# Start of an attention and expert kernel: cumulative sums of both batches in place, copied q rows, gate split in steps

### What does this kernel compute?

```python
def _attn_ref(q, k, v, s):
    scores = scale * np.matmul(q, k.transpose(0, 1, 3, 2))
    s_pos = np.maximum(s, 0.0)
    cum = np.cumsum(s_pos, axis=-1)
    bias = -(cum[:, :, :, None] - cum[:, :, None, :])
    scores = np.where(causal, -1000000000.0, scores + np.minimum(bias, 0.0))
    scores = scores - np.max(scores, axis=-1, keepdims=True)
    attn = np.exp(scores)
    attn = attn / (np.sum(attn, axis=-1, keepdims=True) + 1e-09)
    return np.matmul(attn, v).astype(np.float32)
...
    # _moe_ref: the two largest of logits + log1p(exp(x @ w_noise)) * noise
            h = np.maximum(x[mask] @ w1[e], 0.0)
            out[mask] += top2_w[mask, k, None] * (h @ w2[e])
...
    # _moe2_ref: all experts, P normalized over rows and columns 8 times
        h = np.maximum(x @ w1[e], 0.0)
        out += P[:, e:e + 1] * (h @ w2[e])
```

### What does the change do?

The sums of both batches of head 0 are made in place: the row of s is loaded twice, to 32 partitions for each batch, ScalarE makes the positive part (VectorE did), VectorE makes the high and low rows with a sign and a selector for each row, and ScalarE copies those of the second batch; no DMA is left in this for head 0. Head 1's sums come straight from the high and low tiles by four small DMAs, not through memory. Of the constant q rows, those of slot 0 are still made by ScalarE, those of slot 1 by GpSimd, and those of slot 2 are copied by two DMAs. From head 2 on the second raw k load is issued ahead of q's, and the third v load behind the doubling of k. There are five warm-up products of 256 columns for three of 512, and all later ones have 128 columns. A small copy (rinv) moves behind the first row maxima, and the gate split is done one operation at a step, at steps 57 to 59 and 62 to 64.

```diff
--- before.py
+++ after.py
@@ -154,6 +154,7 @@
         ident_r = sb("ident_r", [P, P], F32R, where=attn)
         row_ones = sb("row_ones", [P, 1], where=attn)
         row_sign = sb("row_sign", [P, 1], where=attn)
+        row_low = sb("row_low", [P, 1], where=attn)
         attn.close()
 
         raw2 = sb("raw2", [P, FC, DM], where=lists_)
@@ -202,13 +203,14 @@
                      y_out.rearrange("p t d -> p (t d)")[0:2 * E, 0:N]]
 
         s_loaded = sem("s_loaded")
+        s_positive = sem("s_positive")
+        rows_copied = sem("rows_copied")
         cum_summed = sem("cum_summed")
         cum_high = sem("cum_high")
         first_rows = sem("first_rows")
         cum_stored = sem("cum_stored")
         cum_low = sem("cum_low")
         ident_rounded = sem("ident_rounded")
-        q_rows_clear = sem("q_rows_clear")
         q_rows_ready = sem("q_rows_ready")
         k_again = [sem(f"k_again{w}") for w in range(RAW_RING)]
         q_loaded = [sem(f"q_loaded{w}") for w in range(RAW_RING)]
@@ -222,7 +224,7 @@
         k_high = sem("k_high")
         low = sem("low")
         const_ready = sem("const_ready")
-        aug_ready = sem("aug_ready")
+        rows_filled = sem("rows_filled")
         rough_ready = sem("rough_ready")
         max_ready = sem("max_ready")
         pad_ready = sem("pad_ready")
@@ -370,7 +372,7 @@
         TAIL_AT = ST * (HD + 1)
         ROUGH_AHEAD, SCORES_AHEAD = 13, 4
 
-        WARM_UPS = 3
+        WARM_UPS = 5
         WARM_TOP2, WARM_RANKS, WARM_GATHER, WARM_BACK = 27, 4, 6, 29
         WARM_TURN = (3, 3, 5)
         GATE_BLOCKS = (NB - 1, NB)
@@ -381,12 +383,13 @@
         LOW_COLS = N // LOW_CHUNKS
         LOWS = 2 * LOW_CHUNKS
         HIGH_AHEAD, LOW_AHEAD = 19, 14
-        W1_LOW_AT, EARLY_AT, GATES_AT = ALL - 4 * DC, ALL - ST, 60
+        W1_LOW_AT, EARLY_AT, GATES_AT = ALL - 4 * DC, ALL - ST, (57, 58, 59, 62, 63, 64)
         EARLY = ST
-        FIRST_ROWS = 32
+        BATCH_ROWS = 32
+        FIRST_ROWS = B * BATCH_ROWS
         CUM_END = FIRST_ROWS + G
         CUM_ROWS = slice(FIRST_ROWS, CUM_END)
-        SECOND_LATER, LAST_ROWS_AT = 2, 4
+        SECOND_LATER = 2
         FIRST_LOWS = (0, 1, 4, 5, 2, 3, 6, 7)
         SECOND_HEAD = {-8: (1, 1, 0), -7: (1, 1, 1), -3: (1, 0, 0), -2: (1, 0, 1)}
 
@@ -442,7 +445,7 @@
 
         @block.sync
         def _(sp):
-            sp.dma_start(cum_s[0:FIRST_ROWS, :], s[0:1, :].to_broadcast([FIRST_ROWS, S])).then_inc(s_loaded, 16)
+            sp.dma_start(cum_s[0:BATCH_ROWS, :], s[0:1, :].to_broadcast([BATCH_ROWS, S])).then_inc(s_loaded, 16)
 
             cum_rows = x_dram[0:2 * H * N // DM].rearrange("a (c d) -> (a c) d", d=P).rearrange("(g x) d -> g (x d)", g=G).rearrange(
                 "g (r s) -> g r s", r=2)
@@ -450,8 +453,11 @@
             def load_raw(h):
                 w = h % RAW_RING
                 sp.dma_start(k_raw[0:HD, w, :], kT[h]).then_inc(k_loaded[w], 16)
+                if h >= 2:
+                    sp.dma_start(k_raw[HD:P, w, :], kT[h]).then_inc(k_again[w], 16)
                 sp.dma_start(q_raw[:, w, :], qT[h]).then_inc(q_loaded[w], 16)
-                sp.dma_start(k_raw[HD:P, w, :], kT[h]).then_inc(k_again[w], 16)
+                if h < 2:
+                    sp.dma_start(k_raw[HD:P, w, :], kT[h]).then_inc(k_again[w], 16)
 
             def load_v(h):
                 w = h % V_RING
@@ -460,15 +466,19 @@
 
             def load_cum(h):
                 w = h % HEADS_RING
-                if h < HEADS_RING:
-                    sp.wait_ge(aug_ready, 2 + h)
-                if h == 1:
+                if h == 2:
+                    sp.wait_ge(rows_filled, 4)
                     sp.wait_ge(cum_stored, 32)
                 sp.dma_start(k_top[w][HD:HD + 2, :].rearrange("r (b s) -> r b s", b=B).bitcast(F32),
                              cum_rows[h * B:(h + 1) * B].rearrange("b r s -> r b s")).then_inc(cum_loaded[w], 16)
 
-            def second_cum(row, part):
-                sp.dma_start(k_top[0][row:row + 1, S:N].bitcast(F32), part[FIRST_ROWS + 1:FIRST_ROWS + 2, :].bitcast(F32)).then_inc(cum_loaded[0], 16)
+            def second_head_cum(row, part):
+                for b in range(B):
+                    at = FIRST_ROWS + B + b
+                    sp.dma_start(k_top[1][row:row + 1, b * S:(b + 1) * S].bitcast(F32), part[at:at + 1, :].bitcast(F32)).then_inc(cum_loaded[1], 16)
+
+            def copy_rows(to, constant):
+                sp.dma_start(to, constant).then_inc(rows_copied, 16)
 
             def double_k(h):
                 w = h % HEADS_RING
@@ -482,21 +492,23 @@
             load_raw(0)
             load_raw(1)
             sp.wait_ge(cum_high, 1)
-            sp.wait_ge(aug_ready, 2)
-            second_cum(HD, cum_h)
+            sp.wait_ge(rows_filled, 3)
+            second_head_cum(HD, cum_h)
             sp.dma_start(cum_rows[:, 0, :], cum_h[CUM_ROWS, :].bitcast(F32)).then_inc(cum_stored, 16)
             sp.wait_ge(cum_low, 1)
-            second_cum(HD + 1, cum_l)
+            second_head_cum(HD + 1, cum_l)
             sp.dma_start(cum_rows[:, 1, :], cum_l[CUM_ROWS, :].bitcast(F32)).then_inc(cum_stored, 16)
+            double_q(0)
             load_v(0)
-            double_q(0)
-            load_cum(1)
             double_q(1)
             sp.wait_ge(low, LOWS)
             load_raw(2)
+            load_v(1)
+            sp.wait_ge(q_rows_ready, 2)
+            copy_rows(q_top[2][HD:ROWS_ROUGH, :].bitcast(F32), q_top[1][HD:ROWS_ROUGH, :].bitcast(F32))
+            copy_rows(q_top[2][ROWS_ROUGH:P, :].rearrange("p (b s) -> p b s", b=B).bitcast(F32),
+                      zeros_g[0:P - ROWS_ROUGH, :].unsqueeze(1).to_broadcast([P - ROWS_ROUGH, B, S]))
             load_cum(2)
-            load_v(1)
-            load_v(2)
             for h in range(2, H):
                 if h >= HEADS_RING:
                     sp.wait_ge(scores_ready, HEAD * (h - HEADS_RING + 1))
@@ -508,6 +520,8 @@
                     for c, g in enumerate((wg, wn, gate2)):
                         sp.dma_start(gates[:, :, c * E:(c + 1) * E], g).then_inc(gates_loaded, 16)
                 double_k(h)
+                if h == 2:
+                    load_v(h)
                 if h + 1 < H:
                     sp.wait_ge(low, LOWS * h)
                     load_raw(h + 1)
@@ -595,7 +609,7 @@
         def _(pool):
             pool.memset(ones[:], 1.0).then_inc(const_ready, 1)
             pool.memset(causal[:], 0.0).then_inc(const_ready, 1)
-            pool.memset(aug[:].bitcast(F32), 0.0).then_inc(aug_ready, 1)
+            pool.memset(aug[:].bitcast(F32), 0.0).then_inc(rows_filled, 1)
             pool.memset(v_sb[:, :, :, 0:1], 1.0).then_inc(const_ready, 1)
             pool.memset(v_sb[:, :, :, VW - 1:VW], 1.0).then_inc(const_ready, 1)
             pool.wait_ge(const_ready, 4)
@@ -607,8 +621,11 @@
             pool.wait_ge(const_ready, 6)
 
             for w in range(HEADS_RING):
-                pool.memset(k_top[w][HD:P, :].bitcast(F32), 1.0).then_inc(aug_ready, 1)
-            pool.memset(q_top[2][HD:P, :].bitcast(F32), 0.0).then_inc(q_rows_clear, 1)
+                pool.memset(k_top[w][HD:P, :].bitcast(F32), 1.0).then_inc(rows_filled, 1)
+            pool.memset(q_top[1][HD:P, :].bitcast(F32), 0.0).then_inc(rows_filled, 1)
+            pool.wait_ge(rows_filled, 5)
+            pool.wait_ge(q_rows_ready, 1)
+            pool.memset(q_top[1][HD:HD + 2, :].bitcast(F32), 1.0).then_inc(q_rows_ready, 1)
 
             def low_part(h, c, k):
                 at, c = c, c if h else FIRST_LOWS[c]
@@ -658,10 +675,6 @@
                     done.then_inc(SP_.w1_ready, 1)
 
             for k in range(-LOW_AHEAD, ALL):
-                if k == LAST_ROWS_AT:
-                    pool.wait_ge(q_rows_clear, 1)
-                    pool.wait_ge(q_rows_ready, 2)
-                    pool.memset(q_top[2][HD:HD + 2, :].bitcast(F32), 1.0).then_inc(q_rows_ready, 1)
                 if k >= 0:
                     cut(k)
                 h, c = low_at(k)
@@ -773,16 +786,17 @@
                         pe.wait_ge(first_rows, 2)
                     else:
                         pe.wait_ge(q_high, h + 1)
-                        pe.wait_ge(cum_loaded[w], 16 * (h // HEADS_RING + (1 if w else 2)))
+                        pe.wait_ge(cum_loaded[w], 16 * (h // HEADS_RING + (0, 4, 1)[w]))
                         if h == 1:
                             pe.wait_ge(first_high, 3)
                         else:
                             pe.wait_ge(k_doubled[w], 16 * (h // HEADS_RING + (w > 1)))
-                    if h < HEADS_RING:
+                    if h < 2:
                         pe.wait_ge(q_rows_ready, h + 1)
+                    if h == 2:
+                        pe.wait_ge(rows_copied, 32)
                 if h == 0 and k == STEPS:
                     pe.wait_ge(q_high, 1)
-                    pe.wait_ge(cum_loaded[0], 32)
                 if k >= 2:
                     pe.wait_ge(max_ready, k - 1)
```

(53 more changed lines are left out.)

### What did one profiled run look like?

One profiled execution on the slowest core, in us unless ns is written; L12 is line 12 of the kernel. 1 busy time (PEld: TensorE's weight loads), 2 busy tenths in 40 slices (PEclk: granted clock), 3 DMA queues, 4 the chain that ended last, 5 costly groups with the idle time before them and its releaser, 6 DMA issues.

```text
span 1203.1 us, 20068 instructions
## 1 busy us (share of the span) xinstructions
PE 1188.2 (99%) x7085; PEld 1062.0 (88%) x7085; DVE 697.3 (58%) x1584; ACT 426.4 (35%) x918; POOL 254.8 (21%) x303
## 2 busy tenths in 40 slices
PE   8999999999999999999999999999999999999998
PEld 6999888888888888889889899899899898898997
DVE  6664775554444451657566575575574675665753
ACT  7675344444344241224123232242241241332320
POOL 8767111111111456201001011011010010110110
PEclk9998999999999999999999999999999999999999
DMA  7770654444455420013120220210211201202102
GB/s 179 182 173 4 246 179 153 155 150 153 180 180 203 161 61 1 1 36 106 36 71 6 64 70 0 70 40 30 70 35 35 70 24 46 70 0 70 35 1 78
DMA packets 40230, 102.81 MB, mean 85 GB/s; under 512 B 4750, under 2 KB 23694, under 8 KB 38010
## 3 DMA queue, kind: packets, MB, share of 16 engines
q1 hardware_dynamic: 33722, 85.70, 22.7%
q0 software_dynamic: 3360, 11.01, 3.0%
q10 hardware_dynamic: 3104, 5.54, 1.4%
HBM read 87.82 MB, written 10.30 MB: 82 GB/s over the span
## 4 chain that ended last, share of the span: by engine, by line
PE 95%; DVE 2%; ACT 1%; DMA 1%; issue 1%; POOL 0%; DVEq 0%; POOLq 0%
PE bank L1164 10%; PE bank L1163 10%; PE bank L1162 9%; PE bank L1118 9%; PE bank L1116 9%; PE bank L1117 9%; PE bank L940 5%; PE bank L942 5%; PE bank L941 5%; PE bank L922 5%; PE bank L924 4%; PE bank L923 4%; PE bank L847 3%; PE bank L828 1%; PE bank L792 1%; PE bank L829 1%
## 5 line engine op out<-in xcount | busy, mean ns | idle before, releaser
L1164 PE MATMUL bank<-part2h,partl 128*128 128x512 f32 x504 | 198.6, 394 | 0.0
L1163 PE MATMUL bank<-part2l,parth 128*128 128x512 f32 x504 | 197.6, 392 | 0.0
L761 POOL TENSOR_TENSOR part2l<-raw_part,part2h 128x512 fp32r<-128x512 f32 x56 | 72.4, 1293 | 589.9 <-ACT part2h L1414 589.9
L1162 PE MATMUL bank<-part2h,parth 128*128 128x512 f32 x504 | 195.7, 388 | 0.0
L1886 DVE SCALAR_TENSOR_TENSOR x_sb<-bank,share_now,x_sb 128x512 f32<-128x512 f32 x126 | 94.1, 747 | 159.5 <-PE bank L1164 159.5
L1118 PE MATMUL bank<-x_forms,forml 128*128 128x288 f32 x448 | 132.1, 295 | 0.0
L1116 PE MATMUL bank<-x_forms,formh 128*128 128x288 f32 x448 | 131.9, 294 | 0.0
L1117 PE MATMUL bank<-x_forms,formh 128*128 128x288 f32 x448 | 131.8, 294 | 0.0
L1565 DVE SCALAR_TENSOR_TENSOR hl<-bank,hh 128x336 fp32r<-128x336 f32 (+1 forms) x88 | 45.7, 519 | 131.5 <-ACT hh L1291 131.3
L922 PE MATMUL bank<-xTh,w1h 128*128 128x336 f32 (+1 forms) x352 | 115.9, 329 | 0.7 <-DVE xTl L1545 0.5
L923 PE MATMUL bank<-xTl,w1h 128*128 128x336 f32 (+1 forms) x352 | 113.9, 324 | 0.0
(11 more groups left out here) (244 smaller groups left out, 2464.2 us busy)
## 6 DMA issues: line engine op xcount, KB each, us to landing
raw<-in_w SPq DMA_DIRECT2D x15, 2048.0 KB, 7.7
raw_part<-in_w1b SPq DMA_DIRECT2D x14, 1024.0 KB, 6.0
raw_part<-in_w2b SPq DMA_DIRECT2D x14, 1024.0 KB, 6.1
k_raw<-in_kT SPq DMA_DIRECT2D x16, 288.0 KB, 5.3
y_dram<-x_sb ACTq DMA_DIRECT2D x16, 256.0 KB, 4.4
q_raw<-in_qT SPq DMA_DIRECT2D x8, 288.0 KB, 5.0
q_two<-w2l SPq DMA_DIRECT2D x8, 288.0 KB, 5.8
x_dram<-x_sb SPq DMA_DIRECT2D x1, 2304.0 KB, 9.2
```

The source lines that it names most:

```text
L1162: pe.matmul(dst, parth[:, l, ts], part2h[:, l, :], start=(l == 0), stop=False)
L1163: pe.matmul(dst, parth[:, l, ts], part2l[:, l, :], start=False, stop=False)
L1164: mm = pe.matmul(dst, partl[:, l, ts], part2h[:, l, :], start=False, stop=(l == FL - 1))
```

### How long did it take before?

| | |
|---|---|
| median of 3 runs | 1203.18 us (1200.78 to 1203.97) |
| the profiled execution: time, span | 1204.84 us, 1203.1 us |
| TensorE (PE) busy | 1188.2 us, 99% of the span |
| weight load (PEld), VectorE (DVE) | 88%, 58% |
| ScalarE (ACT), GpSimd (POOL) | 35%, 21% |
| mean granted TensorE clock | 0.993 |
| chain that ended last | PE 95%, DVE 2%, ACT 1%, DMA 1%, issue 1% |

### What did the forecast say?

TensorE was taken to bound the kernel almost everywhere. From 1203.2 us the prediction took 1.1 us for the wait, 4 us for the clock and 1.8 us for start and second batch together: 1196.3 us, range 1193.3 to 1201.2 us.

### Did it help?

New time over old: 0.9969, so close to no change.

| | before | changed |
|---|---|---|
| median | 1200.78 us (21 runs, 1198.34 to 1204.87) | 1197.64 us (21 runs, 1195.55 to 1199.67) |
| profiled execution: time, span | 1204.84 us, 1203.1 us | 1198.02 us, 1196.3 us |
| mean granted clock of that execution | 0.993 | 0.998 |

The ratio is 0.9969 with a 95% interval of 0.9959 to 0.9979: the changed kernel is about 3 us faster. The two profiled executions differ by more, 6.8 us in both time and span; why is the main lesson here.

What follows compares the result with a forecast made beforehand.

Steps and rivals of the forecast that it cites:

- 4 us for the clock: In the attention behind step 60: the half clock until about 110 us goes along with the wait, saving 4 us.
- The wait of 1.1 us at step 60: TensorE's wait for row maxima behind VectorE's gate split goes once the split is spread over six steps, saving 1.1 us.
- The start, 1.8 us: Earlier, faster Relu on ScalarE moves the first rough product forward about 1.2 us; with the second batch, 1.8 us is counted.
- The second batch without its DMA: At the start, the second batch no longer waits for a DMA of its sums, where VectorE lost 0.77 us.
- the clock falls elsewhere: In the attention, a denser start and new 1 us wait at heads 1 or 2 cost about 5 us: 1204 us.
- the clock falls at step 60 in any case: In the attention, the half clock comes even without the wait, leaving 1200.5 us; no separate chance given.

### Why was the prediction right in direction and too large in size?

The changed kernel took 1197.64 us against 1200.78 us, ratio 0.9969 [0.9959, 0.9979]. The prediction had said 1196.3 us, within 1193.3 to 1201.2 us, as a sum of -1.1, -4 and -1.8 us from 1203.2 us. The time lies in the range; the gain is 3.1 us by the medians (3.7 us by the means) and not 6.9 us. That the time came within 1.3 us is partly luck: the start of the sum, the median of three runs, was 2.4 us above the median of 21, and the gain 3.8 us too large. That the changed kernel's profiled execution has a span of just 1196.3 us is chance too; its time is 1198.02 us.

**The main cause.** Two gains come in every run: about 1.25 us at the start, which every later head keeps, and about 0.9 us at step 60, where TensorE no longer waits behind the gate split on VectorE. Together 2.15 us of the 3.1 us. The single runs agree: where the mean granted clock was 1.000, the changed kernel took 1195.55 to 1196.76 us (7 runs, mean 1196.3) and the kernel before 1198.00 to 1198.68 us (4 runs, mean 1198.4), 2.1 us apart.

A straight line through each kernel's runs, time against mean clock, read off at clock 1.000 (an estimate) gives 1198.3 us for the kernel before, 1197.7 us with only the gate split apart, 1197.3 us with only the start changed and 1196.3 us for the changed kernel: gains of 0.6, 1.0 and 2.0 us.

The rest, about 1 us, goes with the clock: its mean is 0.9988 over 21 runs of the changed kernel and 0.9974 over 29 runs of the one before (timed later; the clocks of the 21 runs before aren't on record), and among the latter 0.001 of clock went with 0.9 us. That this part comes from the wait that is gone isn't shown: with only the gate split apart the mean clock was 0.9976, with only the start changed 0.9977.

**The step that failed: 4 us for the clock, as if in every run.** The prediction took the stretch of half clock behind the wait at step 60 for something that the wait brings and that each run has. In the profiled execution before, the clock was at 0.50 (1.2 GHz) for some 10 us behind a wait of 1.1 us, and comparing it with a kernel that had the wait but not the fall puts the cost at about 4.85 us: as the price of one fall, the 4 us were even a little low.

That a wait can bring the fall is shown for a long one: with the gate split done twice, TensorE waited 4.0 us, the half clock lasted 17 us, and all six runs had mean clocks of 0.991 to 0.993 (1209.94 us, ratio 1.0079 [1.0062, 1.0097]). But behind the wait of about 1 us it is at most sometimes there. Of three traces with that wait (1.09, 0.94 and 1.03 us), only that of the kernel before has it. A mean clock of 0.995 or less stands in 9 of 64 runs of kernels with that wait, in all of the six with the long wait, and in 2 of 46 runs of kernels without it: one at 0.987, without a trace, and one whose clock fell at the start, with the positive part back on VectorE. 9 of 64 against 2 of 46 leaves room for chance, and a mean clock doesn't say where it fell.

Weighted by 9 of 64, 4.85 us are worth about 0.7 us in an average run (an estimate). The profiled execution was one of the longest, 1204.84 us with a mean clock of 0.993; only one of the 21 runs took longer. Taken as typical, it made the term about four times too large, and long runs like it probably also raised the 1203.2 us from which the sum began. The sign was there ahead: the three times before were 1200.78, 1203.18 and 1203.97 us, a spread almost as large as the whole term.

The Trainium skill ("TensorE: Matmul & The Clock Gate", "HAM oscillation — how this bites in real kernels") says that waits of TensorE between products can put its clock back to half. The trace agrees: 4.0 us of waiting, then a granted clock of 0.50 for 17 us.

**The wait of 1.1 us at step 60: right, 0.9 us.** It was VectorE's block of six linked operations. With one block left and everything else changed, the stretch from the rough product to the next scores took 5.65 us, against 4.74 us with the split in six steps; 0.9 us.

**The start, 1.8 us: the size was off, 1.25 us.** The move of the first rough product by about 1.2 us was right, 9.10 to 7.74 us, 1.36 us. Its reason was only half right. The prediction named ScalarE for the positive part first. With nothing but the 10-column copy moved out of the way, the first product already started at 8.08 us, 1.02 of the 1.36 us; the move to ScalarE gave the other 0.34 us, as the changed kernel with the positive part back on VectorE confirms (8.08 us again). That copy took 1.12 us on VectorE while GpSimd filled k rows. The Trainium skill ("SBUF — State Buffer", "Terms") says that these two engines share a pair of ports which one holds for a whole instruction; a copy of 10 columns at 1.12 us fits, no run here isolates it.

**The second batch without its DMA: misread.** The prediction took VectorE's 0.77 us of idle time there for a wait on the DMA and added 0.6 us. In the changed kernel VectorE is still idle for 0.60 us at the same place: that is the turn of the maxima on TensorE. In the kernel before TensorE had no wait ahead of the second batch, so the DMA held nothing up. It came out when the first batch was made earlier without the sums in place: then the second batch started at 12.49 us, 4.41 us behind the first and not 3.55 us as before, with 0.77 us that no engine explains, and about half of the 1.02 us was lost (0.2 us kept at the second head, 0.5 to 0.7 us from the third on). So the sums in place add nothing to the early chain; by this reading they are what lets its lead through. It is inferred: that the DMA ends last there follows from the waits of that product and from a store issued right behind it in the same queue, which landed at 12.6 to 12.7 us in both kernels though it was issued 0.86 us earlier; the landing of the DMA itself isn't in the trace, and no run has the sums in place and nothing else.

**The rivals of the prediction.** The first was that the clock falls elsewhere and takes 5 us back, with a new wait of 1 us at heads 1 or 2. By the terms that it names that comes to 1202.4 us (1196.3 + 5 + 1.1) and not to the 1204 us given; the second, that the clock falls at step 60 in any case, comes to 1200.3 us (1196.3 + 4) and not to 1200.5 us. No new wait of 1 us appeared. The clock falls elsewhere, but briefly. With only the gate split apart, the profiled execution had it at 117 to 121 us; the kernel before had it at 141 to 144 us too. The changed kernel's own trace shows it at 460 us, as the kernel before did at 466 us:

```profile
458.00:460.00 2.00, 2.00 (x7) 1.55 (x7) 0.00 (x0) 0.00 (x0) 2.00 (x1) 0.62 0.00 0
460.00:462.00 2.00, 2.00 (x7) 1.58 (x6) 0.00 (x0) 0.00 (x0) 2.00 (x2) 0.53 0.00 0
462.00:464.00 2.00, 2.00 (x10) 1.64 (x9) 0.00 (x0) 0.00 (x0) 1.92 (x2) 1.00 0.03 8
```

About 3 us at half clock here, against 10 us behind step 60, and TensorE is busy all through. Such short falls are in six of the eight traces. Those near 460 us stand 0.2 to 1.5 us behind 18 products of 8 columns each, which keep TensorE busy for 2.17 us by the profile; all eight traces have these products there, five have the fall. So a wait isn't the only thing that a fall can follow.

**What stays open.** The two parts alone gave ratios of 0.9993 [0.9981, 1.0005] (gate split apart) and 0.9994 [0.9982, 1.0007] (the start); each interval holds 1, and their sum, 1.3 thousandths, is smaller than the 3.1 of both, though the intervals reach down to 1.9 and 1.8 thousandths and so don't exclude it. The split of the gain into start, wait and clock rests on the traces and on the runs at clock 1.000, not on these ratios. Whether the wait of about 1 us brings the half clock at all, and why one run has it there and another doesn't, was not settled. The fewer columns of warm-up products can't be told from none: with the old ones the changed kernel took 1197.72 us. Of the copied q rows, the order of raw k and q and the later v load nothing was tried apart; the lead of the heads doesn't change by more than 0.1 us from head 2 on (1.19 to 1.29 us).

### What carries over to other kernels?

A short block of side work on an engine that feeds TensorE should be spread over steps with slack: here 0.9 us in each run, and about 4.85 us more in the one execution where the clock fell behind the wait. Before a stretch of low clock in one trace goes into a sum, look at the spread of the times and at the profiled execution's own time: a term that not every execution has is to be weighted by how many have it. When a chain at the start is shortened, look for the second condition that ends just ahead of the present one; without taking that too, part of the gain waits there: here about half.

### What did the runs show of the hardware?

- A wait of TensorE needn't bring half clock: of three traces with 0.94, 1.03 and 1.09 us at step 60 only the last has it behind; 1.29 us at the start was not followed by it in one execution, 1.36 us was in another of a nearly equal kernel; with 4.0 us the trace has it for 17 us and all six runs have mean clocks of 0.991 to 0.993.
- Half clock can also follow work: about 3 us of it stand 0.2 to 1.5 us behind 18 products of 8 columns (2.17 us, TensorE shown as busy) in five of eight traces.
- With the granted clock shown as 1.00 in both, the same ten warm-up instructions took 4.03 and 4.63 us in two executions, and the rough products behind them 0.48 and 0.77 us. The Trainium skill ("TensorE: Matmul & The Clock Gate", "What's actually happening") says that the number of slow products at the start changes from run to run of one kernel; the traces agree, of two kernels that have the same products there.
- A copy of 10 columns on VectorE took 1.12 us at 3.39 us, and 0.77 us in the changed kernel at 18.09 us. With the gate split done twice, its cast of 128x64 took 0.20 us at 95.64 us and 0.76 us at 97.47 us, the second ending 0.05 us behind a GpSimd operation. Next to a busy GpSimd a tiny operation isn't free.
